# Linear attention beside a gated layer: attention chunks of batches 1 to 3 taken two by two

**Profiler page.** How to read it: one execution, slowest core, us unless ns; L and a number is a source line. 1 busy time by engine, 2 the same in 40 slices (tenths; PEclk the granted TensorE clock), 3 DMA queues, 4 the chain that set the end, 5 groups by cost and what they waited for, 6 DMA issues and landing times.

```text
span 703.4 us, 13455 instructions
## 1 busy us (share of the span) xinstructions
PE 695.0 (99%) x5572; PEld 666.3 (95%) x5572; DVE 446.3 (63%) x859; ACT 204.3 (29%) x390; POOL 81.6 (12%) x125
## 2 busy tenths in 40 slices
PE   7999999999999999999999999999999999999998
PEld 6789999899998999989999999999999999999998
DVE  7998787996769868669587736381644726331212
ACT  3556111441114311153336222242222322222111
POOL 1033000210002100051212203001300201000000
PEclk9999999999999999999999999999999999999999
DMA  9757323313122231071346312011300200000000
GB/s 286 229 149 179 102 85 98 92 52 101 53 85 86 57 98 52 35 216 45 114 126 225 89 48 67 1 43 61 94 20 34 63 4 34 0 35 1 12 23 34
DMA packets 21358, 56.69 MB, mean 81 GB/s; under 512 B 2404, under 2 KB 14824, under 8 KB 21304
## 3 DMA queue, kind: packets, MB, share of 16 engines
q1 hardware_dynamic: 18104, 44.53, 20.7%
q0 software_dynamic: 3056, 11.26, 6.2%
q10 hardware_dynamic: 144, 0.13, 0.1%
HBM read 46.45 MB, written 9.46 MB: 79 GB/s over the span
## 4 chain that ended last, share of the span: by engine, by line
PE 95%; DMA 2%; DVE 2%; issue 1%; ACT 0%; SPq 0%; DVEq 0%
PE bank L1218 55%; PE bank L1224 9%; PE bank L1228 9%; PE bank L1225 9%; PE bank L1261 3%; PE bank L1298 3%; PE bank L1293 2%; DMA raw_first_a<-in_w_first 1%; PE bank L1447 1%; PE bank L1283 1%; PE bank L1461 1%; PE bank L1249 1%; PE bank L1330 1%; DMA decay_k_q<-in_akq 1%; DVE fwd L965 0%
## 5 line engine op out<-in xcount | busy, mean ns | idle before, releaser
L1218 PE MATMUL bank<-ut_hi,w_c 128*128 128x384 f32 x576 | 162.5, 338 | 0.0
L1165 DVE SCALAR_TENSOR_TENSOR hidden_lo<-bank,hidden_hi 128x384 fp32r<-128x384 f32 x96 | 53.3, 555 | 156.1 <-ACT hidden_hi L885 151.4
L1218 PEld LDWEIGHTS bank<-ut_hi,w_c 128*128 128x128 f32 x576 | 105.3, 188 | 0.5 <-issue 0.5
L885 ACT ACTIVATE hidden_hi<-bank 128x384 fp32r<-128x384 f32 x96 | 47.2, 492 | 198.4 <-PE bank L1218 196.8
L1218 PE MATMUL bank<-ut_lo,w_c 128*128 128x384 f32 x288 | 96.3, 334 | 0.0
L1224 PE MATMUL bank<-w_c_hi,hidden_hi 128*128 128x384 f32 x258 | 86.3, 335 | 0.0
L1225 PE MATMUL bank<-w_c_lo,hidden_hi 128*128 128x384 f32 x258 | 86.2, 334 | 0.0
L1218 PE MATMUL bank<-w_sg_hi,vn_hi 128*128 128x384 f32 x192 | 66.2, 345 | 0.0
L1218 PE MATMUL bank<-w_sg_hi,vn_lo 128*128 128x384 f32 x192 | 64.2, 334 | 0.0
L1218 PE MATMUL bank<-w_sg_lo,vn_hi 128*128 128x384 f32 x192 | 64.2, 334 | 0.0
L1228 PE MATMUL bank<-w_c_hi,hidden_lo 128*128 128x384 f32 x258 | 58.6, 334 | 0.0
(11 more groups left out here) (206 smaller groups left out, 1366.4 us busy)
## 6 DMA issues: line engine op xcount, KB each, us to landing
decay_k_q<-in_akq SPq DMA_DIRECT2D x19, 673.8 KB, 5.1
x_scratch<-x_half SPq DMA_DIRECT2D x8, 579.0 KB
out_tiles<-u_kept SPq DMA_DIRECT2D x24, 192.0 KB, 2.0
values<-in_v SPq DMA_DIRECT2D x18, 192.0 KB, 5.1
x_quarters<-x_scratch SPq DMA_DIRECT2D x16, 168.9 KB
raw_first_a<-in_w_first SPq DMA_DIRECT2D x3, 768.0 KB, 8.8
raw_first_b<-in_w_first SPq DMA_DIRECT2D x3, 768.0 KB, 4.8
raw_weights_b<-in_w_second SPq DMA_DIRECT2D x3, 768.0 KB, 5.3
```

The costliest lines, as they stand in the source:

```text
L885: nc.scalar.activation(hid[0][:, i % 4, :], HB[i % 2][:, 0:HS], ACT.Relu).then_inc(hhi_done, 1)
L1165: nc.vector.scalar_tensor_tensor(out=hid[1][:, i % 4, :], in0=HB[i % 2][:, 0:HS], scalar=0.0, in1=f32(hid[0][:, i % 4, :]), op0=ALU.max, o ...
L1218: ins = nc.tensor.matmul(dst, a, c, start=start and n == 0, stop=stop and n == len(passes) - 1)
```

**Timings so far.**

| | before |
|---|---|
| time, median of 3 runs | 706.5 us (705.43 to 709.0) |
| span of the profiled execution | 703.4 us |
| TensorE busy | 695.0 us (99%) |
| VectorE busy | 446.3 us (63%) |
| ScalarE busy | 204.3 us (29%) |
| TensorE busy in 0 to 20 us, and in 20 to 40 us | 15.99 us, 18.58 us |
| TensorE's share of the chain that ended last | 95% |

**Reference program.**

```python
# 1: attention with a decayed state, for each head
state = alpha_t[:, None] * state + outer(k_t, v_t)
y_t = q_t @ state
# 2: gated layer on y
u, v = split(gelu(y @ w_in))                      # 512 columns each
v_s = einsum('ts,bsd->btd', w_sg, norm(v) * g_ln) + b_sg
x = y + (u * v_s) @ w_out
# 3: Fourier mixing over tokens and channels, and an MLP
r = x + real(fft(fft(x, axis=1), axis=2))
out = r + relu(norm(r) @ w_ch1) @ w_ch2           # 384 -> 1536 -> 384
```

**Change tried.** Batches 1 to 3 take their chunks in pairs. A step `turn` transposes the keys of both chunks of a pair, without the sixth chunk, whose turned keys nothing reads; this is left out in batch 0 too. A step `scores` forms the scores of both chunks, into four banks, of which bank 3 is lent by the large products when the attention needs it; the large products go round among four banks. A step `out` updates the state by both chunks and forms both outputs; for the second chunk the scores on values come before the state on queries. Keys, queries, turned keys and masked scores have a second buffer; the gated tile has one in place of three; the forward scan is written over the raw decays; the total decay of a chunk is copied out. VectorE's and ScalarE's steps of a chunk are split more finely (`mask`, `add`, `lo`, `copy`), and all order tables, those of batch 0 too, are new. The core of the diff:

```diff
-P1_ORDER = ([("x", t) for t in range(2, NT)] + [("prep", 0), ("query", 0), ("v", 0), ("v", 1), ("v", 2), ("scores", 0)]
-            + [("load", 1), ("v", 3), ("prep", 1), ("v", 4), ("out", 0), ("carry", 1), ("query", 1), ("v", 5)]
-            + [("u", 0), ("u", 1), ("u", 2), ("scores", 1), ("load", 2), ("u", 3), ("u", 4), ("prep", 2), ("out", 1)]
-            + [("carry", 2), ("query", 2), ("u", 5), ("u", 6), ("u", 7), ("scores", 2), ("load", 3), ("prep", 3), ("s", 0)]
-            + [("out", 2), ("carry", 3), ("query", 3), ("s", 1), ("scores", 3), ("load", 4), ("prep", 4), ("s", 2)]
-            + [("out", 3), ("carry", 4), ("query", 4), ("s", 3), ("scores", 4), ("load", 5), ("prep", 5), ("s", 4)]
-            + [("out", 4), ("carry", 5), ("query", 5), ("load", NT), ("s", 5), ("s", 6), ("s", 7), ("scores", 5)]
-            + [("end", 0), ("next x", 0), ("next x", 1), ("out", 5)])
-ATTENTION_STEPS = ("load", "prep", "query", "carry", "scores", "out")
+P1_ORDER = ([("x", 2), ("x", 3), ("x", 4), ("x", 5), ("v", 0), ("load", 1), ("prep", 1), ("v", 1), ("v", 2)]
+            + [("v", 3), ("query", 1), ("v", 4), ("turn", 0), ("load", 2), ("mask", 0), ("v", 5), ("u", 0), ("u", 1)]
+            + [("load", 3), ("scores", 0), ("mask", 1), ("add", 0), ("carry", 1), ("prep", 2), ("copy", 0), ("u", 2), ("load", 4)]
+            + [("u", 3), ("u", 4), ("out", 0), ("u", 5), ("query", 2), ("add", 1), ("u", 6), ("u", 7), ("copy", 1)]
+            + [("s", 0), ("prep", 3), ("lo", 0), ("s", 1), ("lo", 1), ("carry", 2), ("turn", 1), ("s", 2), ("query", 3)]
+            + [("copy", 2), ("lo", 2), ("s", 3), ("mask", 2), ("mask", 3), ("add", 2), ("carry", 3), ("prep", 4), ("query", 4)]
+            + [("scores", 1), ("lo", 3), ("add", 3), ("out", 1), ("carry", 4), ("s", 4), ("add x", 0), ("copy", 3), ("lo", 4)]
+            + [("load", 5), ("s", 5), ("prep", 5), ("lo", 5), ("turn", 2), ("query", 5), ("s", 6), ("lo", 6), ("s", 7)]
+            + [("next prep", 0), ("load", 6), ("lo", 7), ("mask", 4), ("scores", 2), ("copy", 4), ("mask", 5), ("end", 0), ("add", 4)]
+            + [("carry", 5), ("next x", 0), ("copy", 5), ("out", 2), ("next query", 0), ("next x", 1)])
+ATTENTION_STEPS = ("load", "prep", "query", "turn", "scores", "mask", "out", "add", "carry", "copy")
...
-        GB = bank[0:5]
         SC, KY = bank[5:7], bank[7]
-        HB, ACC, FB = bank[0:2], bank[2:5], bank[5:8]
+        GB, LENT = [bank[0], bank[1], bank[2], bank[4]], bank[3]
+        TURNED, SCORED = (bank[6], bank[7]), ((bank[5], bank[6]), (bank[7], LENT))
+        STATED = (bank[5], bank[6])
+        HB, ACC, FB = [bank[0], bank[3]], GB[1:4], bank[5:8]
...
         def v_bank(b, t):
-            return first_bank("v", t)[0] if b == 0 else GB[(NT + t) % 5]
+            if b == 0:
+                return first_bank("v", t)[0]
+            return GB[t % 4] if t else LENT
 
         def u_bank(b, i):
-            return first_bank("u", i)[0] if isinstance(b, int) and b == 0 else GB[(2 * NT + i) % 5]
+            return first_bank("u", i)[0] if isinstance(b, int) and b == 0 else GB[(i + 2) % 4]
 
         def x_bank(b, t):
-            return bank[3] if b == 0 else GB[t % 5]
+            if b == 0 or t == 1:
+                return LENT
+            return GB[0] if t in (0, NT - 1) else GB[t - 1]
+
+        def s_bank(i):
+            return LENT if i % 2 else GB[0]
+
+        def y_tile(n, t):
+            return yn[n % 2][:, t, :] if t < NT - 1 else yn_last[n % 2][:]
+
+        def y_bank(c):
+            return KY if c % 2 == 0 else STATED[0] if c < NT - 1 else STATED[1]
+
+        def turned(n, c):
+
+            return NK * n + min(c, NK)
+
+        def lent_before(b, step, i):
+
+            steps = [x for x in (P1_FIRST_PE if b == 0 else P1_ORDER) if x[0] == "scores" or x[0] == "s" and x[1] % 2]
+            before = [x for x in steps[:steps.index((step, i))] if x[0] != step]
+            return before[-1][1] if before else None
...
-            def attend(n, step, c, bufs=set_a, ky=KY):
-                i = NT * n + c
-                if step == "scores":
-                    act.wait_ge(kt_done, i + 1)
-                    nc.scalar.copy(bufs["kn"][:].rearrange(flat), ky[:, 0:G * PR]).then_inc(kn_done, 1)
+            def attend_first(step, c, bufs, ky):
+                if step == "scores" and c < NK:
+                    act.wait_ge(kt_done, c + 1)
+                    nc.scalar.copy(bufs["kn"][:].rearrange("p (h n) -> p h n", h=H), by_head(ky)).then_inc(kn_done, 1)
                 if step == "out":
-                    act.wait_ge(y_done, 2 * (i + 1))
-                    nc.scalar.copy(yn[n % 2][:, c, :], ky[:, 0:DM]).then_inc(yn_done, 1)
+                    act.wait_ge(y_done, 2 * (c + 1))
+                    nc.scalar.copy(y_tile(0, c), ky[:, 0:DM]).then_inc(yn_done, 1)
+
+            def attend(n, step, i):
+                if step == "turn":
+                    for c in range(2 * i, min(2 * i + 2, NK)):
+                        act.wait_ge(kt_done, turned(n, c + 1))
+                        nc.scalar.copy(kn[c % 2][:].rearrange("p (h n) -> p h n", h=H),
+                                       by_head(TURNED[c % 2])).then_inc(kn_done, 1)
+                if step == "copy":
+                    act.wait_ge(y_done, 2 * (NT * n + i + 1))
+                    nc.scalar.copy(y_tile(n, i), y_bank(i)[:, 0:DM]).then_inc(yn_done, 1)
...
+            def mask_scores(i, sm, sc):
+                for x in range(2):
+                    dve.wait_ge(sc_done, 2 * i + x + 1)
+                    nc.vector.tensor_tensor(sm[:, :, x, :], sc[x][:].rearrange("p (a t) -> p a t", a=4),
+                                            mask[:].unsqueeze(1).to_broadcast([P, 4, P]),
+                                            ALU.mult).then_inc(sm_done, 1)
+
+            def add_state(n, c, kv_bank):
+                dve.wait_ge(kv_done, 2 * (NK * n + c + 1))
+                kv = kv_bank[0:PR, 0:G * PP].rearrange("p (g n) -> p g n", g=G)
+                if c == 0:
+                    nc.vector.tensor_copy(st[:], kv).then_inc(st_done, 1)
+                else:
+                    dve.wait_ge(std_done, NK * n + c)
+                    nc.vector.tensor_tensor(st[:], kv, std[:, c % 2], ALU.add).then_inc(st_done, 1)
...
+            def attend(n, step, c):
+                i, raw, rev = NT * n + c, set_a["raw"], set_a["rev"]
+                fwd = raw[:, 0:NA]
+                if step == "prep":
+                    dve.wait_ge(akq_in[0], 16 * (NT * (n - 1) + c + 3))
+                    dve.wait_ge(fwd_done, i)
+                    nc.vector.memset(by_group(resets)[:, :, 0], 1.0).then_inc(ones_done, 1)
+                    dve.wait_ge(ones_done, i + 1)
+                    if i == NT:
+                        dve.wait_ge(std_done, NT - 2)
+                    nc.vector.tensor_tensor_scan(rev[:, NA - 2::-1], raw[:, NA - 1:0:-1], resets[:, NA - 1:0:-1], 1.0,
+                                                 ALU.mult, ALU.add).then_inc(rev_done, 1)
+                    dve.wait_ge(rev_done, i + 1)
+                    need(dve, std_done, NK * (n - 1) + NK - 1 + c if c < 2 else NK * n + c - 2)
+                    nc.vector.tensor_copy(total[:, c % 2, :], by_group(rev)[:, :, 0]).then_inc(total_done, 1)
+                    dve.wait_ge(sc_done, 2 * (i - 1))
+                    nc.vector.tensor_tensor(kd[c % 2][:], keys_queries(raw)[:, 0], by_group(rev)[:, :, 1:],
+                                            ALU.mult).then_inc(kd_done, 1)
+                if step == "query":
+                    nc.vector.reciprocal(by_group(resets)[:, :, 0], by_group(rev)[:, :, 0]).then_inc(g_inv_done, 1)
+                    dve.wait_ge(g_inv_done, i + 1)
+
+                    nc.vector.tensor_tensor_scan(fwd, fwd, resets[:], 0.0, ALU.mult, ALU.add).then_inc(fwd_done, 1)
+                    dve.wait_ge(fwd_done, i + 1)
+                    dve.wait_ge(y_done, 2 * (i - 1))
+                    nc.vector.tensor_tensor(qu[c % 2][:], keys_queries(raw)[:, 1],
+                                            fwd.rearrange("p (g n) -> p g n", g=G)[:, :, 1:], ALU.mult).then_inc(qk_done, 1)
+                if step == "carry":
                     dve.wait_ge(st_done, states(n, c))
-                    dve.wait_ge(std_zeroed, 1)
-                    need(dve, y_done, 2 * (i - 1))
-                    for j in range(2):
-                        at, cols = slice(j * HR, j * HR + D), slice(j * D, (j + 1) * D)
-                        ins = nc.vector.tensor_tensor(std[at, c % 2, :, cols], st[at, :, cols],
-                                                      by_group(rev)[at, :, 0:1].to_broadcast([D, G, D]), ALU.mult)
-                    ins.then_inc(std_done, 1)
-                if step == "scores":
-                    for x in range(2):
-                        dve.wait_ge(sc_done, 2 * i + x + 1)
-                        nc.vector.tensor_tensor(sm[:, :, x, :], sc[x][:].rearrange("p (a t) -> p a t", a=4),
```

(240 more changed lines are left out.)

131 lines of the change are left out of this document (66 added, 65 removed), and 4 rows, old and new, of the table FIRST_ACT.

**Forecast.** TensorE, busy 20.00 of 20 us, was taken to bound the attention of batches 1 to 3; 1.4 us of transposes plus 2.9 us of edges made 4.3 us off 706.5, forecast as 702.5 us, range 698.5 to 706.5.

**Outcome.** Slower: a run takes 0.97% more time than it did.

The changed kernel took 712.27 us (median of 5, 709.2 to 717.1) against 706.2 us before (705.43 to 709.0), a ratio of 1.0097 with a 95% interval of 1.0069 to 1.0125: about 1% slower, where 702.5 us had been forecast. (A ratio here is estimated from all executions, so it is not the quotient of the two medians.) The profiled execution is the longest of the five (717.1 us, span 715.3 us), so its start of batch 0 may look worse than in the others, whose spans went from 707.4 to 714.9 us; one of them had a mean granted clock of 1.00 and still took 712.18 us.

A forecast was written before the change was run, and what follows sets the result against it.

The forecast's parts named there:

- its step of 0.17 us: In batches 1 to 3, a large matmul normally starts 0.17 us after the one before it (161.03 less 160.85).
- left-out key transposes: Four unread key transposes of each batch's last chunk, 0.48 us per batch; 1.4 us off over three batches, batch 0 uncounted.
- edges: Extra 0.10 to 0.11 us entering or leaving small groups on TensorE; 0.32 us less per pair, 2.9 us over nine pairs.
- small savings inside the groups: Small hidden turn-rounds inside TensorE's groups of small matmuls may add a microsecond or two of saving.
- losses from the banks: Four general banks instead of five, and the lent one, may with the start take back a microsecond or two.
- the rearranged start: Batch 0's new order of steps may, together with the banks, take back a microsecond or two.
- The saving: TensorE work and group changes removed in the attention of batches 1 to 3: 1.4 + 2.9 = 4.3 us off.
- The feared wait of half a microsecond in each pair: TensorE waits for VectorE or ScalarE, nine pairs, plus 2 us in batch 0: about 709 us; slower by over 0.5%: 0.09.

**Why the prediction was wrong.**

The forecast was 702.5 us, faster; measured were 712.27 us, 1% slower than before.

**What failed is the premise that a large matmul keeps its step of 0.17 us.** (The two starts that the forecast subtracts are 0.18 us apart; the mean in the trace before is 173.6 ns.) The forecast added up what the pairs take from TensorE: left-out key transposes, and edges, the tenth of a microsecond that is lost each time TensorE goes from the large matmuls to a group of small ones or back. For the large matmuls themselves the sum had no term. But the new buffers of the attention make its region of SBUF 128 bytes larger, and with it nearly all that the layers multiply with their weights moves 128 bytes further from them. The mean step of a 384-column matmul goes from 173.6 to 175.9 ns and that of a 512-column one from 228.8 to 232.9 ns. In the trace, some 2,800 and 200 such steps make 2,800 x 2.4 ns + 200 x 4.1 ns = 7.5 us, in stretches where TensorE sets the time from the first product to the last. **This is the main cause, shown by itself: the kernel before with those 128 bytes inserted and nothing else took 713.76 us against 705.93 us, 7.8 us more, at a step of 175.94 ns; the changed kernel with the shift made 512 bytes has a step of 173.64 ns again.** The rival that the new round of PSUM banks slows the matmuls falls with the same two runs, since the banks differ between them and the step does not follow them.

**The second failed term was mis-sized: the forecast let small savings inside the groups and losses from the banks and "the rearranged start", "a microsecond or two" each way, cancel.** Two steps whose loads land late were put in front of work that TensorE waits for: a weight split on ScalarE in front of the copy of chunk 1's outputs (TensorE stood 4.2 us), and the keys of batch 1's second chunk on VectorE in front of a normalisation (0.8 and 1.9 us). In the first gap, at 24.1 us, the granted clock fell to 0.50, the lower of its two levels, 1.2 GHz, and stayed there until 30.9 us; nine 512-column matmuls that began at 27.58 us took 3.7 us up to the next group, and nine at 35.75 us, back at 2.4 GHz, took 2.2 us. The Trainium skill's page "TensorE: Matmul & The Clock Gate", section "Part 1: The HAM clock gate", says that an idle TensorE drops to half rate; the trace agrees, with 0.53 and 0.50 granted in the windows from 24 to 30 us. With the two steps moved behind that work the changed kernel took 709.19 us, 3.1 us less, and in the profiled run these gaps were gone; with the distance mended as well, the same move took 4.2 us (708.82 to 704.59 us). The cost differs from run to run, and so do the landing times: the load in front of the first weight split landed at 19.6 us in the trace of the changed kernel and at 17.7 us in that with the two steps moved. That the landing times make the cost vary is likely, but was not tested.

**The saving was right in its mechanism; its full size did not arrive in the time.** 4.3 us were forecast for three batches, 1.4 us for each. With distance and start mended, the two stretches that hold the whole attention of batches 2 and 3 went from 87.1 to 86.0 us and from 87.0 to 84.9 us, 1.6 us on average, 0.8 us of new gaps in the first already paid. TensorE goes into small groups less often than forecast: scores and outputs of a pair can stand together as one group. The feared wait of half a microsecond in each pair did not come: behind 75 us of the changed kernel's trace, TensorE waited 1.5 us in all. But the kernel as a whole took 704.59 us against 705.93 us, ratio 0.9961 (0.9937 to 0.9985): 1.3 us by the medians, 2.8 us by the ratio. In the trace, batch 3's gated layer gave 0.8 us back (0.6 us is a new wait for a gated tile), and the start, which holds batch 1's attention, gained 0.2 us only, with some 2 us of waits more than before.

**How far the sum closes.** By the ratios, the changed kernel stands 6.8 us above the one before. Moving the two steps of the start takes 2.3 us of it, mending the distance then 7.3 us, and the 2.8 us of saving are left. Taken the other way round, the distance counts 5.2 us and the start 4.4 us. By the medians the distance counts less, 4.6 and 3.5 us. Each ratio is known to about 2 us either way, and their differences less well. So that the distance costs time is borne out from both sides, with 7.8 us when it was inserted and 7.5 us by the steps as the best figures for its size, while the start and the saving are known only roughly.

**What to carry to other kernels.**

When a change adds or resizes a tile in a hand-placed SBUF layout, compare the step from start to start of matmuls that the change does not touch; if it moved while the granted clock did not, compare the addresses of operands and weights before looking for waits. Here a pad that made the shift 512 bytes in place of 128 took the longer steps back, and in the kernel before a shift of 256 bytes cost nothing. And in a fixed order on one engine, a step that waits for a load belongs behind the work that the busiest engine waits for, above all at the start, where the same load landed some 2 us earlier in one trace than in another.

**What the runs showed of the hardware.**

- The pace of float32r matmuls with a weight load for each depends on where a matmul's two operands, the one that is loaded and the one that is streamed, lie to each other in SBUF: 128 bytes further apart than before cost 1.4% (175.9 for 173.6 ns), 256 and 512 bytes nothing, and 128 bytes on all tiles together nothing. It shows as a fixed row of 168 to 182 ns that repeats every 18 matmuls, with no idle time, no wait and a granted clock of 1.00, so neither the table of waits nor the chain shows it.
- The Trainium skill's page "TensorE: Matmul & The Clock Gate", section "Step-by-step: what each phase is for", says that loading the next weights takes no read bandwidth from the running matmul. In the good placements no run here contradicts it; with 128 bytes inserted the step is 2.4 ns longer, and since it follows the distance and not the address, the two operands' reads do not look independent there. What in the memory or the engine makes them meet was not shown.
